# The last group of a fused kernel in two halves of 256 tokens

## The chip, the cores and the metric

One core of a Trainium2 chip runs the kernel. The metric is the device time of one execution in microseconds, as the median of several runs. The core has a matrix engine (TensorE, PE in the profile), VectorE (DVE), ScalarE (ACT), GpSimd (POOL) and SyncE (SP), which issues the DMAs. Each works through its own list of instructions in order, and semaphores tie the lists together. TensorE writes to eight PSUM banks of 128 x 512 f32.

## The reference

Three layers follow each other: a linear attention with decaying state, an MLP with a gate, and a soft mixture of 8 experts with 4 slots each.

```python
y[:, :, t] = r_t @ (state + u*k_t (x) v_t); state = w_t*state + k_t (x) v_t    # (4, 8, 768, 48)
x = y as (3072, 384)
h = x @ w_in                                    # (3072, 2048)
x = (h * clip(h + 3, 0, 6) / 6) @ w_out         # (3072, 384)
logits = x @ phi                                # (3072, 32)
d = exp(logits - max over tokens) / (sum over tokens)
slot_input = d.T @ x                            # 32 slots, 4 for each expert
slot_out[e] = relu(slot_input[e] @ w1[e]) @ w2[e]     # 384 -> 1024 -> 384
c = exp(logits - max over slots) / (sum over slots)
out = c @ slot_out                              # (3072, 384)
```

## The kernel before

**Units and steps.** A unit is one chunk of 128 tokens of one batch; four units (one chunk of all batches, 512 tokens) are a group, and there are six groups. The loop runs over `STEPS` = 96 steps: step s computes ff tile i = s % 16 (128 of 2048 hidden columns) of group g = s // 16, while the attention of the next group runs in the same steps. Its last unit is finished before step 80, where the last group (g = 5) starts.

**A step.** TensorE computes hid = w_in tile x tokens in nine matmuls, as f16 high and low parts (`mlp`, L603: three per 128 rows of the model). ScalarE makes relu (`relu_step`, L1493), VectorE the gated tile (`gate`, L1072) and then its transpose in 32 x 32 blocks, which goes to the ring in SBUF (`turn_gated`, L1088). Two hid banks alternate, so step s waits for gate s - 2.

**Logits.** x is never formed. `w_phi` = w_out @ phi is made early, and the logits of a group come from `add_logits` (L655), four ff tiles at a time, in four column groups of TensorE; a 128 x 128 matmul with `fold` then adds the four partial sums. In the last group `add_last_logits` (L669) does it for two halves of 256 tokens in two banks (`last_l`), after steps 85, 89, 93 and behind the last one.

**Softmax over tokens.** It is kept online. After each group come the maximum and its comparison with the running one (`group_maximum` L1107, `last_maximum` L1124), the weights by Exp (`weigh`, L1515), their 32 x 32 transposes (`turn_weight`), the sum, and alpha, the factor for what was summed so far. In `gather_slots` (L712) TensorE multiplies the weights with the ring: 64 matmuls in 32 x 32 tiles, in four rounds r, into four banks. `add_slots` (L1158) adds the result to `acc`, with alpha. For the last group there is no `add_slots`: `fold_earlier` and `fold_last` (L822, L827) sum `acc` and the last gather in PSUM, with alpha and the inverse sum as factors in small matrices, after VectorE and ScalarE have copied the gather's banks to SBUF (`dg_last`).

**The tail.** Behind the last step stand, in this order on TensorE: the last logits with transposes of c (`turn_c`) between them, the two folds of logits, natural logits, two filler matmuls (`stay_warm`), the gather, the fold, w_out (`apply_w_out`), the slots' transposes, and then the experts. The first expert group needs w1 of experts 0 to 3, the second of 4 to 7. c is computed for groups 0 to 4 during the last group, and for the last group in the tail.

**Loads.** SP issues the experts' weights in a fixed order, each behind the wait for the place in SBUF that it overwrites: w1 of experts 5 and 6 into `w_split`, as steps no longer need the w_in tiles (L443 to L455), of expert 7 into `gated`, and w2 of experts 0 and 1 into the ring after the last gather (L461).

## Time and profile before

| | us |
|---|---|
| median of three runs | 408.07 (407.99 to 408.35) |
| profiled execution | 409.01, span 406.3 |

| engine | busy us | share of the span |
|---|---|---|
| TensorE | 391.6 | 96% |
| VectorE | 329.2 | 81% |
| ScalarE | 208.1 | 51% |
| GpSimd | 210.5 | 52% |

The span is what the profiler saw between the first and the last instruction; the execution's own time has 2.7 us more around it. The busy share is an average over attention, MLP, tail and experts, and says little about any one of them. Times in rows are microseconds from the span's start. A matmul's duration includes the drain of the array, so the distance between two starts is what one costs in a stream.

### The profile page before, as it was taken

The numbers are of one execution on the slowest core, as the hardware profiler recorded it, in microseconds if no ns is written. First come the engines' busy times: TensorE is split into PE (matmuls) and PEld (weight loads), VectorE is DVE, ScalarE is ACT, GpSimd is POOL, SyncE is SP. The second block draws the span as 40 slices with busy tenths as digits, with TensorE's granted clock in tenths as the row PEclk, the third lists the DMA queues.
The fourth block names the chain that finished last, engine by engine and source line by source line (L and its number), as shares of the span: only waits on it lengthen the run. The fifth ranks groups of instructions, "written<-read, shape, count | busy, mean of one in ns | idle before, by whom it ended". The sixth has DMA issues, their size and how long they took to land.

```text
span 406.3 us, 10112 instructions
## 1 busy us (share of the span) xinstructions
PE 391.6 (96%) x3977; PEld 210.1 (52%) x3977; DVE 329.2 (81%) x536; ACT 208.1 (51%) x449; POOL 210.5 (52%) x200
## 2 busy tenths in 40 slices
PE   8999999999999999999999999999999999999981
PEld 3885555555455555555555555455544434543430
DVE  7997899898989898989989998999866986661251
ACT  3576488774555658365655556654433334321151
POOL 2444786878567677657776578865840012010000
PEclk9999999999999999999999999999999999999996
DMA  8999422468133134304430331241007199779929
GB/s 236 338 407 328 137 67 63 126 235 294 39 128 106 27 124 128 113 20 126 128 115 15 128 114 63 81 128 60 2 2 311 54 423 377 224 298 412 388 112 356
DMA packets 16543, 69.37 MB, mean 171 GB/s; under 512 B 2160, under 2 KB 3184, under 8 KB 14832
## 3 DMA queue, kind: packets, MB, share of 16 engines
q1 hardware_dynamic: 16496, 68.73, 47.9%
q8 instruction: 31, 0.51, 0.5%
q14 instruction: 16, 0.13, 0.1%
HBM read 64.00 MB, written 4.72 MB: 169 GB/s over the span
## 4 chain that ended last, share of the span: by engine, by line
PE 74%; DVE 10%; issue 6%; ACT 5%; DMA 2%; POOL 0%; SPq 0%; DVEq 0%; POOLq 0%; ACTq 0%
PE hid L617 13%; PE hid L619 12%; PE hid L618 12%; PE l_ps L665 5%; PE sc_ps L501 4%; PE l_ps L728 3%; PE hid L887 3%; PE inc_ps L530 2%; PE y_ps L600 2%; DVE gated L1076 1%; ACT relu L1495 1%; PE hid L868 1%; PE k_ps L511 1%; PE sc_ps L868 1%; PE y_ps L576 1%
## 5 line engine op out<-in xcount | busy, mean ns | idle before, releaser
L617 PE MATMUL hid<-x_split,w_split 128*128 128x512 f16 x285 | 108.3, 380 | 0.3 <-DVE gated L1076 0.3
L619 PE MATMUL hid<-x_split,w_split 128*128 128x512 f16 x285 | 108.0, 379 | 0.0
L618 PE MATMUL hid<-x_split,w_split 128*128 128x512 f16 x285 | 108.0, 379 | 0.0
L1495 ACT ACTIVATE relu<-hid,three 128x512 f32<-128x512 f32 x95 | 65.1, 685 | 82.2 <-PE hid L619 81.7
L1076 DVE SCALAR_TENSOR_TENSOR gated<-relu,hid 128x512 f32<-128x512 f32 x95 | 64.4, 678 | 24.3 <-ACT relu L1495 23.9
L1097 DVE STREAM_TRANSPOSE ring<-gated 128x512 f32<-128x512 f32 x96 | 68.2, 711 | 3.2
L1701 POOL TENSOR_TENSOR att<-att 128x1024 f16<-128x1024 f32 x20 | 40.2, 2011 | 39.7 <-ACT att L1383 39.7
L617 PEld LDWEIGHTS hid<-x_split,w_split 128*128 128x128 f16 x285 | 27.7, 97 | 36.7 <-issue 6.3
L619 PEld LDWEIGHTS hid<-x_split,w_split 128*128 128x128 f16 x285 | 27.8, 98 | 33.7
L1710 POOL TENSOR_TENSOR att<-att 112x512 f32<-112x512 f32 x21 | 25.5, 1215 | 36.5 <-DVE att L976 26.9
L618 PEld LDWEIGHTS hid<-x_split,w_split 128*128 128x128 f16 x285 | 27.8, 98 | 24.7
L1451 ACT ACTIVATE x_split<-y_ps 128x384 f16<-128x384 f32 x24 | 11.8, 490 | 38.1 <-PE y_ps L600 38.1
L501 PEld LDWEIGHTS sc_ps<-att 48*128 48x128 f32 x384 | 23.3, 187 | 9.4 <-issue 7.2
L501 PE MATMUL sc_ps<-att 48*128 48x128 f32 x384 | 27.9, 284 | 0.0
L1383 ACT ACTIVATE att<-att 128x1024 f16<-128x1024 f32 x20 | 21.2, 1058 | 11.8 <-DVE att L1017 10.7
L728 PE MATMUL sc_ps<-ring,soft 32*32 32x512 f32 x384 | 26.1, 598 | 0.0
L728 PE MATMUL k_ps<-ring,soft 32*32 32x512 f32 x192 | 25.7, 598 | 0.0
L1722 POOL TENSOR_TENSOR att<-att 112x512 f32<-112x512 f32 x19 | 23.1, 1215 | 3.0 <-DVE att L997 3.0
L1017 DVE TENSOR_TENSOR att<-sc_ps,mask 128x1024 f32<-128x1024 f32 x19 | 22.7, 1195 | 0.2 <-issue 0.2
L1668 POOL TENSOR_TENSOR att<-att 128x384 f32<-128x384 f32 x20 | 20.9, 1047 | 1.6
L665 PE MATMUL l_ps<-gated,w_phi 128*32 128x512 f32 x160 | 21.3, 605 | 0.0
L589 PE MATMUL y_ps<-att 128*128 128x48 f16 x160 | 21.0, 185 | 0.0
(302 smaller groups left out, 865.8 us busy)
## 6 DMA issues: line engine op xcount, KB each, us to landing
att<-nat_dram SPq DMA_DIRECT2D x20, 576.0 KB, 4.1
att<-rkT_dram SPq DMA_DIRECT2D x22, 448.0 KB, 5.6
att<-wT_dram SPq DMA_DIRECT2D x22, 226.2 KB, 4.6
att<-w_dram SPq DMA_DIRECT2D x3, 1536.0 KB, 9.6
out_dram<-w_split SPq DMA_DIRECT2D x11, 384.0 KB, 3.9
att<-w_dram SPq DMA_DIRECT2D x5, 768.0 KB, 10.4
stage<-w_in_dram SPq DMA_DIRECT2D x2, 1536.0 KB, 13.9
ring<-w_outT_dram SPq DMA_DIRECT2D x1, 3072.0 KB, 15.8
```

The costliest lines, as they stand in the source:

```text
L501: last = pe.matmul(sc_bank[j][:, cols], k_dec[n % 2][rows, cols], r_dec_of(n)[rows, cols], start=True, stop=True)
L617: pe.matmul(hid[s % 2][:], high, x_high, start=(q == 0), stop=False)
L618: pe.matmul(hid[s % 2][:], high, x_low, start=False, stop=False)
L619: last = pe.matmul(hid[s % 2][:], low, x_high, start=False, stop=(q == KT - 1))
L665: pe.matmul(l_ps[SLOTS * c:SLOTS * (c + 1), :], w_phi[:, i * SLOTS:(i + 1) * SLOTS], gated_tile(g * FT + i), start=(m == 0), stop=(m == 3) ...
L728: ins = pe.matmul(dg_bank_of(g, a)[SLOTS * c:SLOTS * (c + 1), :], weight_T[SLOTS * a:SLOTS * (a + 1), b * SLOTS:(b + 1) * SLOTS], ring_gro ...
L1076: nc.vector.scalar_tensor_tensor(gated_tile(s), relu_tile(s), 6.0 * GATE, hid[s % 2][:], ALU.min, ALU.mult).then_inc(gated_done, 1)
L1097: nc.vector.transpose(ring_tile(s), gated_tile(s)).then_inc(gated_turned, 1)
L1495: nc.scalar.activation(relu_tile(s), hid[s % 2][:], ACT.Relu, bias=three[:], scale=GATE / H_SCALE)\
L1701: nc.gpsimd.tensor_tensor(scores_lo, scores, scores_hi, ALU.subtract).then_inc(scores_lo_done, 1)
L1710: nc.gpsimd.tensor_tensor(dst, keys, decay, ALU.mult).then_inc(k_dec_done, 1)
L1722: nc.gpsimd.tensor_tensor(dst, receptance, decay, ALU.mult).then_inc(r_dec_done, 1)
```

## The change

The last group's 16 steps are cut another way. Step 80 + j no longer holds one ff tile of 512 tokens but two ff tiles of 256 tokens: steps 80 to 87 do all 16 tiles of the first 256 tokens, steps 88 to 95 those of the second. Each half has its own round of the online softmax, so there are seven rounds instead of six. Part by part:

- TensorE: 18 matmuls of 256 columns a step (`half_tile`), and in the last step two tiles in two banks.
- Logits come in eight pieces ("pairs") of four matmuls, behind steps 84, 85, 87, 88, 90, 92, 94, and the last behind the last step. The first no longer waits for `acc_added`. The first half's logits are folded behind step 89.
- The first half's maximum, weights, transpose and sum (`half_maximum`, `weigh_half`, `turn_half_weight`, `add_half_sum`) stand in steps 90 and 91 of ScalarE and VectorE.
- The gather has two rounds for each half (`gather_half`), 64 matmuls as before. Round 0 of the first half stands between the two parts of the last pair of logits, round 1 behind the transposes of c, then the second half's two rounds into four other banks (`late_dg_bank`). It also waits for c's copy and the copied logits.
- The first half's gather is copied to `dg_half`, 128 x 512 in four copies. The fold has three terms: `acc` by both alphas, the first half by the second alpha, and the last half by one (`fold_first_half` is new). The inverse of the sum is applied at the copy of `slot_part`.
- `turn_c(0)` moves behind w_out, its copy behind the slots' copies. The fillers on `k_ps` and two behind w_out go. The last group's part of c (`c_exp(1)` and what VectorE does for it) moves behind the fold.
- turn_x, high_x and low_x of the last unit move behind the matmuls, relu and gate of step 78; step 80 waits for two units' x, step 88 for all four.
- SP: w1 of expert 5 waits for step 91 instead of 87; that of experts 6 and 7 comes in three pieces each, later by some steps; w2 of expert 0 waits for the first half's gather, that of expert 1 for the end of the fold.

```diff
...
+LAST = STEPS - FT
+HALF_STEPS = FT // 2
+GH = GT // 2
...
+        dg_half = [ring[:, 6 * GT:7 * GT], ring[:, 7 * GT:8 * GT], ring[:, 16 * GT:17 * GT], spare[:, 1152:1152 + GT]]
...
+        late_dg_bank = [y_ps[:, :], inc_ps[:, :], hid[0][:, :], hid[1][:, :]]
+        fold_bank = sc_bank
+        c_bank = [sc_bank[0], hid[0], sc_bank[1]]
...
+        LAST_LOGITS = {4: 0, 5: 1, 7: 2, 8: 3, 10: 4, 12: 5, 14: 6}
+        def logits_of(s):
+            return 4 * (s // 4 + 1) if s < LAST else LAST + 4 * ((s - LAST) // 2 + 1)
...
-            sp.wait_ge(hid_ready, STEPS - FT // 2)
+            sp.wait_ge(hid_ready, STEPS - FT // 4)
...
+            for part in range(3):
+                cols = slice(w_free[part], w_free[part + 1])
+                sp.wait_ge(*((hid_ready, STEPS - 2), (hid_ready, STEPS - 1), (late_hid_ready, 1))[part])
+                sp.dma_start(w1_place[6][:, cols], w1[6][:, cols]).then_inc(w1_in[1], 16)
...
+            sp.dma_start(w2_place[0], w2[0]).then_inc(w2_in[0], 16)
+            sp.wait_ge(slots_folded, 8)
+            sp.dma_start(w2_place[1], w2[1]).then_inc(w2_in[0], 16)
...
+            def half_tile(to, i, half):
+                tokens = (EARLIER, LATER)[half]
+                for q in range(KT):
+                    high, low = w16[:, i, 0, q, :], w16[:, i, 1, q, :]
+                    x_high, x_low = (x16[:, (C - 1) % 2, a, q, tokens] for a in range(2))
+                    pe.matmul(to, high, x_high, start=(q == 0), stop=False, skip_group_check=True)
+                    pe.matmul(to, high, x_low, start=False, stop=False, skip_group_check=True)
+                    last = pe.matmul(to, low, x_high, start=False, stop=(q == KT - 1), skip_group_check=True)
+                return last
...
+                if s >= LAST:
+                    half, pair = divmod(i, HALF_STEPS)
+                    for t in range(2):
+                        last = half_tile(hid[s % 2][:, t * GH:(t + 1) * GH], 2 * pair + t, half)
...
+            def add_last_logits(pair, tiles):
+                half, m = divmod(pair, 4)
+                if pair == 0:
                     pe.wait_ge(folded_copied, C - 1)
-                for half in halves:
-                    pe.wait_ge(gated_done, (C - 1) * FT + 4 * m + 4)
-                    if m == 3 and half:
+                if pair == 4:
+                    pe.wait_ge(x_lo_done, UNITS)
+                for c in tiles:
+                    i, s = 4 * m + c, LAST + 2 * pair + c // 2
+                    pe.wait_ge(gated_done, s + 1)
+                    if i == FT - 1 and half:
                         pe.wait_ge(late_gated_done, 1)
-                    for c in range(4):
-                        i = 4 * m + c
-                        ins = pe.matmul(last_l[half][SLOTS * c:SLOTS * (c + 1), :], w_phi[:, i * SLOTS:(i + 1) * SLOTS],
-                                        gated_tile((C - 1) * FT + i)[:, (EARLIER, LATER)[half]], start=(m == 0),
-                                        stop=(m == 3), skip_group_check=True)
-                        if m == 3 and half:
-                            ins.then_inc(late_l_ready, 1)
-                        elif m == 3 or half:
-                            ins.then_inc(l_ready, 1)
+                    pe.matmul(last_l[half][SLOTS * c:SLOTS * (c + 1), :], w_phi[:, i * SLOTS:(i + 1) * SLOTS],
+                              gated_tile(s)[:, (EARLIER, LATER)[c % 2]], start=(m == 0), stop=(m == 3),
+                              skip_group_check=True).then_inc(l_ready, 1)
...
+            def gather_half(half, r):
+                if r == 0:
+                    pe.wait_ge(gated_turned, LAST + HALF_STEPS * (half + 1))
+                    pe.wait_ge(weight_turned, C + half)
+                    pe.wait_ge(acc_added, 4 * (C - 1))
+                    if half:
+                        pe.wait_ge(logits_done, C)
+                        pe.wait_ge(cT_done, 1)
+                for a in range(4):
+                    for c in range(4):
+                        b = 4 * r + c
+                        at = (half * HALF_STEPS + b) * SLOTS
+                        ins = pe.matmul((dg_bank, late_dg_bank)[half][a][SLOTS * c:SLOTS * (c + 1), :],
+                                        weight_T[SLOTS * a:SLOTS * (a + 1), at:at + SLOTS],
+                                        ring_half(half, a)[:, :, b, :], start=(r == 0), stop=(r == 1),
+                                        skip_group_check=True)
+                        if r == 1:
+                            ins.then_inc(dg_ready, 1)
...
+                if s >= LAST and i in LAST_LOGITS:
+                    add_last_logits(LAST_LOGITS[i], range(4))
+                if s == LAST + HALF_STEPS + 1:
...
+            add_last_logits(7, (0, 1))
+            gather_half(0, 0)
+            add_last_logits(7, (2, 3))
+            last_natural_logits(0)
+            fold_last_logits(1)
+            last_natural_logits(1)
+            pe.wait_ge(c_lo_done, 1)
+            pe.wait_ge(c_hi_done, 2)
+            turn_c(1)
+            gather_half(0, 1)
+            for r in range(2):
+                gather_half(1, r)
+            pe.wait_ge(fold_scales_done, 2)
+            for q in dg_half_copied:
+                pe.wait_ge(q, 2)
+            pe.wait_ge(w_out_in, 16)
             for half in range(2):
                 for a in range(4):
                     fold_earlier(a, half)
-            pe.wait_ge(logits_done, C)
-            pe.wait_ge(w_out_in, 16)
-            for half in range(2):
+                for a in range(4):
+                    fold_first_half(a, half)
                 for a in range(4):
                     fold_last(a, half)
-            stay_warm(1, y_ps)
+            stay_warm(1, k_ps)
...
-            stay_warm(2, y_ps)
+            turn_c(0, 0, 5)
...
+            turn_c(0, 5, 8)
...
+            half_maximum(1)
+            copy_cT(1)
+            turn_half_weight(1)
+            sum_half_weight(1)
+            dve.wait_ge(alpha_done, C)
+            nc.vector.tensor_scalar(fold_half[:], fold32, late_alpha, None, ALU.mult).then_inc(fold_scales_done, 1)
+            dve.wait_ge(fold_scales_done, 1)
+            nc.vector.tensor_scalar(fold_acc, fold_half[:], alpha, None, ALU.mult).then_inc(fold_scales_done, 1)
+            dve.wait_ge(dg_ready, 16 * C)
+            for a in (1, 3):
+                nc.vector.tensor_copy(dg_half[a], dg_bank[a]).then_inc(dg_half_copied[0], 1)
+            for half in (EARLIER, LATER):
+                for a in (1, 3):
+                    dve.wait_ge(dg_ready, 16 * C + 4 * a + 4)
+                    nc.vector.tensor_copy(dg_last[a][:, half], late_dg_bank[a][:, half]).then_inc(dg_copied[0], 1)
+            for half in range(2):
+                dve.wait_ge(slots_folded, 4 * half + 4)
+                nc.vector.transpose(dgT[:, 8 * half:8 * half + 8, :].rearrange("p i s -> p (i s)"),
+                                    fold_bank[half][:, EARLIER]).then_inc(dgT_done, 1)
+            add_half_sum(1)
+            dve.wait_ge(run_sum_done, C + 1)
+            then(nc.vector.tensor_scalar(run_sum, run_sum, 1e-9, None, ALU.add))
+            nc.vector.reciprocal(run_sum, run_sum).then_inc(sum_inv_done, 1)
...
+            copy_half_parts(1)
+            weigh_half(1)
+            copy_logits(C - 1)
+            scale_earlier(1)
+            act.wait_ge(dg_ready, 16 * C)
+            for a in (0, 2):
+                nc.scalar.activation(dg_half[a], dg_bank[a], ACT.Copy).then_inc(dg_half_copied[1], 1)
+            act.wait_ge(group_sum_done, C)
             for half in (EARLIER, LATER):
                 for a in (0, 2):
+                    act.wait_ge(dg_ready, 16 * C + 4 * a + 4)
+                    nc.scalar.activation(dg_last[a][:, half], late_dg_bank[a][:, half], ACT.Copy).then_inc(dg_copied[1], 1)
+            c_exp(1)
+            act.wait_ge(sum_inv_done, 1)
...
+                nc.scalar.activation(slot_part[:, cols], inc_ps[:, cols], ACT.Copy, scale=run_sum).then_inc(slot_part_done, 1)
...
```

## Rows read from the trace of the kernel before

**Rows 1.** The page, part 2: granted TensorE clock in 40 slices, in tenths.

```profile
PEclk9999999999999999999999999999999999999996
```

**Rows 2.** The chain that ended last, 326 us on: start, us, what.

```profile
326.80 0.61 DVE gated L1076
327.45 0.39 PE hid L617
...
354.37 0.63 PE l_ps L728 x4
...
358.82 1.00 PE hid L824 x16
...
361.24 2.72 PE inc_ps L837 x32
...
365.30 5.34 PE hid L868 x48
370.64 2.58 PE sc_ps L868 x24
```

**Rows 3.** Stages: length, busy us of PE, PEld, DVE, ACT, POOL, clock, DMA share.

```profile
327.40:349.10 21.70, 21.65 (x131) 10.27 (x131) 15.25 (x25) 8.56 (x13) 4.10 (x4) 1.00 0.90 358
349.10:354.30 5.20, 4.89 (x48) 3.07 (x46) 3.64 (x10) 2.35 (x7) 0.00 (x0) 1.00 0.71 246
```

**Rows 4.** Timeline at a place with logits: start, us, engine, line, operation.

```profile
335.02 0.38 PE L619 MATMUL hid<-x_split,w_split 128*128 128x512 f16 x1
...
335.33 0.64 PE L679 MATMUL l_ps<-gated,w_phi 128*32 128x256 f32 x8
...
335.78 0.61 PE L679 MATMUL y_ps<-gated,w_phi 128*32 128x256 f32 x8
...
336.33 0.39 PE L617 MATMUL hid<-x_split,w_split 128*128 128x512 f16 x1
```

**Rows 5.** The same timeline, first and last matmul of the last step.

```profile
347.16 0.27 PE L629 MATMUL hid<-x_split,w_split 128*128 128x256 f16 x1
...
349.01 0.27 PE L631 MATMUL inc_ps<-x_split,w_split 128*128 128x256 f16 x1
```

**Rows 6.** The same timeline, tail.

```profile
349.83 0.42 DVE L1084 SCALAR_TENSOR_TENSOR gated<-relu,inc_ps 128x256 f32<-128x256 f32 x1
...
350.40 0.64 PE L679 MATMUL y_ps<-gated,w_phi 128*32 128x256 f32 x8
...
351.73 0.65 PE L689 MATMUL y_ps<-soft,fold 128*128 128x256 f32 x2
...
352.22 0.61 PE L707 MATMUL hid<-ident,spare 128*96 128x128 f16 x8
...
352.42 0.42 DVE L1131 TENSOR_REDUCE stats<-y_ps 128x1 f32<-128x256 f32 x1
...
352.66 1.03 PE L701 MATMUL inc_ps<-fold,soft 128*128 128x32 f32 x8
...
353.20 0.47 ACT L1523 ACTIVATE soft<-l_ps,stats 128x256 f32<-128x256 f32 x1 [1.66 <-DVE stats L1134]
...
353.78 0.77 DVE L1146 STREAM_TRANSPOSE soft<-soft 128x256 f32<-128x256 f32 x2 [0.61 <-ACT soft L1523]
...
355.29 0.68 DVE L1188 COPY att<-hid 96x1024 f16<-96x1024 f16 x1
```

**Rows 7.** Groups, 321 to 349.2: count | busy, mean ns | idle before, releaser.

```profile
L1495 ACT ACTIVATE relu<-hid,three 128x512 f32<-128x512 f32 x11 | 7.6, 689 | 20.4 <-PE hid L619 20.4
...
L1097 DVE STREAM_TRANSPOSE ring<-gated 128x512 f32<-128x512 f32 x12 | 8.5, 712 | 0.4
L1076 DVE SCALAR_TENSOR_TENSOR gated<-relu,hid 128x512 f32<-128x512 f32 x11 | 7.5, 679 | 5.9 <-ACT relu L1495 5.9
```

**Rows 8.** The DMA issue of line 444: start, and us from issue to landing.

```profile
L444 SPq DMA_DIRECT2D w_split<-w_dram x1: 328/328/328, 331.5 to 331.5; - x1
...
DMA to landing us min/median/max: 13.0/13.0/13.0
```

More of the change, by code:

```diff
@@ L153, in ring_group, with ring_half @@
             return rows.rearrange("p (k b i) -> p k b i", k=FT, b=FT)
+        def ring_half(half, a):
+            rows = ring[SLOTS * a:SLOTS * (a + 1), half * HALF_STEPS * GT:(half + 1) * HALF_STEPS * GT]
+            return rows.rearrange("p (k b i) -> p k b i", k=FT, b=HALF_STEPS)
         def gated_tile(s):
@@ L613, in mlp @@
                     pe.wait_ge(gated_done, s - 1)
-                for q in range(KT):
-                    high, low = w16[:, i, 0, q, :], w16[:, i, 1, q, :]
-                    x_high, x_low = x16[:, g % 2, 0, q, :], x16[:, g % 2, 1, q, :]
-                    pe.matmul(hid[s % 2][:], high, x_high, start=(q == 0), stop=False)
-                    pe.matmul(hid[s % 2][:], high, x_low, start=False, stop=False)
-                    last = pe.matmul(hid[s % 2][:], low, x_high, start=False, stop=(q == KT - 1))
+                if s >= LAST:
+                    half, pair = divmod(i, HALF_STEPS)
+                    for t in range(2):
+                        last = half_tile(hid[s % 2][:, t * GH:(t + 1) * GH], 2 * pair + t, half)
+                else:
+                    for q in range(KT):
+                        high, low = w16[:, i, 0, q, :], w16[:, i, 1, q, :]
+                        x_high, x_low = x16[:, g % 2, 0, q, :], x16[:, g % 2, 1, q, :]
+                        pe.matmul(hid[s % 2][:], high, x_high, start=(q == 0), stop=False)
+                        pe.matmul(hid[s % 2][:], high, x_low, start=False, stop=False)
+                        last = pe.matmul(hid[s % 2][:], low, x_high, start=False, stop=(q == KT - 1))
                 last.then_inc(hid_ready, 1)
@@ L624, in last_mlp @@
                 pe.wait_ge(state_added, LAST_INC - B)
-                for half, tokens in enumerate((EARLIER, LATER)):
-                    for q in range(KT):
-                        high, low = w16[:, FT - 1, 0, q, :], w16[:, FT - 1, 1, q, :]
-                        x_high, x_low = (x16[:, (C - 1) % 2, a, q, tokens] for a in range(2))
-                        pe.matmul(last_hid[half], high, x_high, start=(q == 0), stop=False)
-                        pe.matmul(last_hid[half], high, x_low, start=False, stop=False)
-                        last = pe.matmul(last_hid[half], low, x_high, start=False, stop=(q == KT - 1))
-                    last.then_inc((hid_ready, late_hid_ready)[half], 1)
+                for t in range(2):
+                    half_tile(last_hid[t], FT - 2 + t, 1).then_inc((hid_ready, late_hid_ready)[t], 1)
             def weigh_phi(q):
@@ L760, in _ @@
                     stay_warm(2, hid[0])
-            for s in range(END):
+            for s in range(STEPS):
                 n, phase = unit_of(s)
                 g, i = divmod(s, FT)
-                if phase == 1 and n > B + 1 and is_unit(n - 1):
+                if phase == 1 and B + 1 < n < UNITS:
                     turn_x(n - 1)
@@ L772, in _ @@
                     last_mlp()
+                if phase == 1 and n == UNITS:
+                    turn_x(n - 1)
                 if s == 0:
@@ L1221, in _ @@
             scan_prefix(B + 1)
-            for s in range(END):
+            for s in range(STEPS):
                 n, phase = unit_of(s)
@@ L1310, in _ @@
                     turn_gated(s)
+                if phase == 1 and n == UNITS:
+                    low_x(n - 1)
                 if s == STEPS - 1:
@@ L1322, in _ @@
                 .then_inc(c_sub_done, 1)
-            for half in (EARLIER, LATER):
-                for a in (1, 3):
-                    dve.wait_ge(dg_ready, 16 * (C - 1) + 4 * a + 4)
-                    nc.vector.tensor_copy(dg_last[a][:, half], dg_bank[a][:, half]).then_inc(dg_copied[0], 1)
-            for half in range(2):
-                dve.wait_ge(slots_folded, 4 * half + 4)
-                nc.vector.transpose(dgT[:, 8 * half:8 * half + 8, :].rearrange("p i s -> p (i s)"),
-                                    hid[half][:, EARLIER]).then_inc(dgT_done, 1)
             c_inverse(1)
@@ L1340, in _ @@
                     .then_inc(slots_done, 1)
+            copy_cT(0)
             dve.wait_ge(c_hi_done, 4)
@@ L1573, in _ @@
             high_scores(B)
-            for s in range(END):
+            for s in range(STEPS):
                 n, phase = unit_of(s)
@@ L1608, in _ @@
                         last_relu(half)
+                if phase == 1 and n == UNITS:
+                    high_x(n - 1)
                 if s == 0:
@@ L1768, in _ @@
             diag_values(B)
-            for s in range(END):
+            for s in range(STEPS):
                 n, phase = unit_of(s)
```

216 lines of the change are left out of this document (94 added, 122 removed).

## The prediction, made before the changed kernel was timed

> **What bounds the kernel now.** I read the page's clock line first, then the chain of waits, a table of stages, the timeline and the DMA issues. TensorE's granted clock is full (2.4 GHz) in every slice but the last [rows 1], so nothing can come from the clock in the stretch at issue. The chain [rows 2] runs from VectorE's gate that ends at 327.4 us into TensorE's matmuls, and from there through the second gather (354.37), the fold (358.82), w_out (361.24) to the expert weights (365.30). In the table of stages [rows 3] TensorE is busy 21.65 of 21.70 us until the last hid matmul, and 4.89 of 5.20 in the tail of small dependent operations behind it. The reader is to see two things: the last group's steps have no idle time in TensorE to fill, and the waits of the tail are already filled, with 16 c transposes, natural logits and two fillers. The change moves work from the second stretch to the first and takes part of the filling elsewhere.
>
> **The anchor.** Until 327.45 both kernels should agree. Step 86 waits for gate 84, which VectorE issues behind the earlier group's additions [rows 2]; those don't change. By then the old order has issued two pieces of logits (both halves of m = 0) and the new one two as well (pairs 0 and 1). The slightly longer steps before this point hide in the same wait: 0, up to 0.2 were the cover gone.
>
> **Steps 86 to 95.** A step is nine 512-column matmuls, 0.216 us each, 1.94 us. In 256-column pieces the trace shows 18 in the last step: 17 distances from 347.16 to 349.01 [rows 5] are 0.109 each, so 1.96 a step. Ten steps: +0.2 (bounds 0 and 0.4, if 36 TensorE instructions a step should not keep that pace throughout).
>
> Logit pieces: the last hid matmul before such a place starts at 335.02 and has issued at 335.24; the two pieces start at 335.33 and 335.78, the next hid matmul at 336.33 [rows 4]. A piece of four matmuls is 0.45, and each interruption of the f16 stream costs 0.19 more. Before there were two places with two pieces (2 x 1.09 = 2.18), now five with one (5 x 0.64 = 3.20): +1.02. The fold of the first half (0.50 by the distance from 351.73 to the next work at 352.22 [rows 6], with its interruption 0.65; bounds 0.4 and 0.8) now stands in the stream too: +0.65.
>
> Waits: a gate costs 0.69 on ScalarE and 0.68 on VectorE behind its step [rows 7], less than the next step's 1.96. The half's softmax puts on VectorE a maximum 0.42 with its lowering 0.2, a transpose 0.39, a sum of about 0.42 and an addition 0.2 (1.7 us in all [rows 6]) ahead of gates 90 and 91; a gate plus a ring transpose leave 0.6 to 1.2 us of each step. Gate 90 comes, by adding these up from the end of step 89, just before step 92 is ready; gate 91 comes 0.3 after pair 5 asks for it. +0.3 (bounds 0 and 1.7, the whole softmax). Sum of the loop: 0.2 + 1.0 + 0.65 + 0.3 = **+2.15**.
>
> At this place a rule of the Trainium skill speaks for the change. By "TensorE: Matmul & The Clock Gate" (Part 2, What happens when you issue a matmul, and Architectural detail), TensorE draws weight loads ahead of running matmuls, and 32x32 sub-arrays can compute while others still load. By it an interruption would cost nothing, and the sum would be 1.1 less (five times 0.19 and the fold's 0.15). The trace disagrees for these shapes, 0.19 per place, and that row is used.
>
> **From the last hid matmul (E) to the fold.** Before, E is 349.12 and the fold starts at E+9.7 by the chain [rows 2]. The links [rows 6]: last gate E+0.7 to 1.13, second piece of logits E+1.28, second fold E+2.6, its maximum E+3.3, exponential E+4.1, first transposed weights and gather E+5.25, gather 4.45.
>
> After: half of pair 7 needs only step 94 and starts at E+0.1. The first of the gather's four rounds follows (4.45 / 4 = 1.1), so the other half of pair 7 starts at E+1.7 instead of 1.28: +0.4. The round is thus not free. It carries on: copy, fold E+3.05, maximum E+3.75, exponential E+4.55, done E+5.0. Meanwhile TensorE does the half's natural logits (half of 1.03), c's eight transposes (0.6) until E+4.6, then round 1 of the first half until E+5.7. On VectorE the copy of c (0.68) now stands in front of the transposed weights, E+4.7 to 5.4, so the weights are turned at E+5.8, half of 0.77 later. Two rounds, 2.2 us, follow: E+8.05. VectorE then still has the sum, two small scales (0.25 each, by the 0.21 of a one-column operation and its distance) and two 128x512 copies of the first half's gather (0.7 each, as a gate or ring transpose [rows 7]); 5.8 + 0.42 + 0.5 + 1.4 gives E+8.1, so the fold starts at E+8.25. Against E+9.65 that is **-1.4**. Bounds: -2.4 if neither the first round nor c's copy delays the chain, -0.8 if TensorE's pieces are interrupted at 0.2 more each.
>
> Removed here: the two fillers on k_ps and c(0)'s transposes, which lay in waits; worth 0 now, and TensorE stays occupied by the gather in their place.
>
> **Fold, w_out, slots.** The fold had four groups of four (earlier and last, two halves), now six: the earlier accumulator, the first half and the last each with its own scale. Beside the eight copies of the banks the old one went from 358.82 to 361.24 [rows 2]. Two groups more at 0.45 are +0.9, of which 0.2 hide while the copies are late: **+0.7** (bounds 0 and 1.0). The inverse of the sum moves from the fold to the copy of slot_part; VectorE has it ready some 1.5 us before w_out ends: 0 (up to 0.2). Five of c(0)'s transposes take the place of two fillers; the other three stand between the slots and the experts' first matmul: **+0.15** (0 to 0.3; eight take 0.61 [rows 6]). c's maximum and exponential on VectorE and ScalarE come later, but their user is far on: 0.
>
> **Loads.** SP's queue now waits for step 91 before the load of expert 5, which had been issued at 331.5 and landed 13.0 later [rows 8]; it goes to about 341.8. The last w1 piece is issued near 353.5. Its user, the second expert group, starts at 370.64 before [rows 2] and later now. Even at 13.0 it lands at 366.5: 0. The load of w2's expert 0 goes 2.5 us earlier, that of expert 1 some 3 later; before, neither delayed TensorE, which is continuous from 365.3 on in the chain.
>
> **Sum.** 2.15 - 1.4 + 0.7 + 0.15 = +1.6 us. The profiled execution took 409.01 (span 406.3 and 2.7 around it) and becomes 410.6. The median of the runs lies 0.94 below that execution; I add to the median: 408.07 + 1.6 = **409.7**.
>
> **Rivals.**
> A, no change: the chain is covered whole: the round in front of pair 7 delays nothing (-0.4), c's copy doesn't hold the weights (-0.4), the first half's fold runs while the last banks are copied (-0.45). 408.4. For it: all three are reorderings of work beside copies. Against: TensorE has one order, and in it each stands ahead of what is waited for. The same time, 408.6, comes out if the interruptions of the stream cost nothing (1.1 less), and this case holds both. That second way is the one that the rule of the Trainium skill cited above would give.
> B, faster: the pieces in the loop run beside the f16 stream. Place: the five logit pieces and the fold in steps 87 to 94. With each at 0.22 instead of 0.64 (and 0.65) the loop loses 5 x 0.42 + 0.43 = 2.5 us, and the time is 407.2. It decides from 0.38 per piece (six pieces then give back the 1.6). For it: a piece uses 32 columns per matmul, and the clock and engine would allow it. Against: 0.45 per piece in every place in the trace.
> C, VectorE becomes the bound of steps 88 to 93: c's inverse, the half's maximum, transpose and sums all reach TensorE through the gates, 1.7 more. 411.4. For it: TensorE has two hid banks only, and a late gate is a stall. Against: 5.9 us of waits for ScalarE in front of the gates [rows 7].
> D, the late loads hold the second expert group. It needs a landing after 372, 18 us after the issue; each us beyond is a us of time. Nothing near it in the rows: at 2 us, 411.7.
>
> **How the numbers follow.** Forecast 0.52, A 0.18, B 0.15, C 0.13, D 0.02. The predicted time is the forecast's, 409.7; its own range, with its terms at half their bounds, is 408.7 to 410.8. To leave no more than 2 in 10 out the range takes A, C's near part and the edge of B: 407.3 to 411.3. A difference of 0.2% (0.8 us) is what a measurement tells from none. Faster: B, 0.15. Same, 407.25 to 408.9: A and the forecast's low edge, 0.20. Slower: 0.65.
>
> **What would show it.** In the changed trace: step 86 starts at 327.4 to 327.6; the distance over a logit piece is 0.64; the last hid matmul ends at 351.3; pair 5 waits 0.3 for VectorE; the first round stands before the last logits; the copy of c stands between the maximum and the weights' transpose; the fold starts near 359.5, w_out near 362.6, the experts near 367.0. After that all is shifted alike. It is wrong if pieces cost under 0.4, if the hid stream ends before 350.3, or if gather to w_out starts before 361.2.

## The result: 410.0 us, 0.5% slower

| | before | after |
|---|---|---|
| median of 17 executions | 408.19 us | 410.0 us |
| span of the profiled execution | 406.3 us | 408.3 us |

The ratio of the times is 1.0049, 95% interval 1.0029 to 1.007. One execution further down (of the kernel before with more TensorE instructions: 500.79 us, at a granted clock of 0.752) was slow as a whole and is left out of its median and ratio. The forecast was 409.7, range 407.3 to 411.3. By the spans the kernel lost 2.0 us. The 2.7 us around the span that the prediction took from the profiled execution of before was unusual: of after it is 1.7, and also 1.7 in the variants of before below. It cancels in the forecast, which adds to the median.

The clock line of the page is digit for digit that of [rows 1], so the two traces can be laid over each other. First the chain of after, the pieces that answer to [rows 2] and the end: start, us, what.

```profile
326.69 0.60 DVE gated L1121
327.35 0.28 PE hid L619
...
356.46 0.63 PE y_ps L765 x4
...
358.98 0.57 PE sc_ps L849 x8
...
362.03 2.84 PE inc_ps L866 x32
...
366.48 5.29 PE hid L913 x48
371.77 2.58 PE sc_ps L913 x24
...
392.60 0.34 PE k_ps L983
392.96 3.39 DVE w_split L1423 x7
396.35 3.43 DMA out_dram<-w_split
```

Step 86 starts 0.1 earlier, the fold 0.16 later, w_out 0.79 and the experts 1.18 later (1.13 in the timeline, where a piece isn't cut at the end of the one before it). All of this is before 367, and it is +1.2 only. The rest of the 2.0 us must come behind it.

The lengths of the stages, from the start of each to the start of the next (first matmul of step 86, last hid matmul, fold, w_out, transposes of the slots, first expert matmul, first output matmul, end of the span), in us:

| | 86 at | to last hid | to fold | to w_out | to slots | to experts | to output | to end |
|---|---|---|---|---|---|---|---|---|
| before | 327.45 | 21.56 | 9.74 | 2.42 | 3.26 | 0.85 | 26.19 | 14.83 |
| after | 327.35 | 23.42 | 8.14 | 3.05 | 3.41 | 1.04 | 26.19 | 15.70 |
| difference | -0.10 | +1.86 | -1.60 | +0.63 | +0.15 | +0.19 | 0 | +0.87 |

The differences add up to +2.00, the difference of the spans. The last column is the surprise: the change doesn't touch a line of the output stage. Of before it starts at this piece of the chain:

```profile
391.47 0.34 PE k_ps L938
```

The stages of the change, length, busy us of PE, PEld, DVE, ACT, POOL, clock, DMA share and GB/s, in the view of [rows 3]:

```profile
327.30:350.90 23.60, 23.55 (x222) 18.27 (x222) 16.68 (x30) 9.46 (x16) 3.41 (x3) 1.00 0.82 324
350.90:358.90 8.00, 7.89 (x156) 3.90 (x154) 5.44 (x14) 2.77 (x7) 0.00 (x0) 1.00 0.97 341
```

TensorE has no idle time in either: what was added to the loop is paid whole, and the tail is now one block of TensorE's work. The timeline at a piece of logits, at the fold of the first half and at pair 5 (start, us, engine, line, operation) answers to [rows 4]:

```profile
331.18 0.27 PE L621 MATMUL hid<-x_split,w_split 128*128 128x256 f16 x1
331.38 0.64 PE L702 MATMUL l_ps<-gated,w_phi 128*32 128x256 f32 x8
331.95 0.28 PE L619 MATMUL hid<-x_split,w_split 128*128 128x256 f16 x1
...
336.46 0.27 PE L621 MATMUL hid<-x_split,w_split 128*128 128x256 f16 x1
336.57 0.60 PE L708 MATMUL l_ps<-soft,fold 128*128 128x256 f32 x2
337.00 0.27 PE L619 MATMUL hid<-x_split,w_split 128*128 128x256 f16 x1
...
343.46 0.27 PE L621 MATMUL hid<-x_split,w_split 128*128 128x256 f16 x1
343.67 0.71 PE L702 MATMUL y_ps<-gated,w_phi 128*32 128x256 f32 x8
344.30 0.28 PE L619 MATMUL hid<-x_split,w_split 128*128 128x256 f16 x1
```

From start to start a hid matmul is 0.11. So a piece costs 331.95 - 331.18 - 0.11 = 0.66, the fold 0.54 - 0.11 = 0.43, and pair 5 0.84 - 0.11 = 0.73, 0.07 above the others: its wait for gate 91. The tail, which answers to [rows 6]:

```profile
350.77 0.27 PE L621 MATMUL inc_ps<-x_split,w_split 128*128 128x256 f16 x1
350.98 0.63 PE L702 MATMUL y_ps<-gated,w_phi 128*32 128x256 f32 x4
351.53 0.63 PE L765 MATMUL l_ps<-ring,soft 32*32 32x512 f32 x4
...
352.63 0.62 PE L702 MATMUL y_ps<-gated,w_phi 128*32 128x256 f32 x4
...
353.76 0.70 PE L708 MATMUL y_ps<-soft,fold 128*128 128x256 f32 x2
...
354.57 0.42 DVE L1173 TENSOR_REDUCE stats<-y_ps 128x1 f32<-128x256 f32 x1 [1.75 <-PE y_ps L708]
...
355.27 0.47 ACT L1589 ACTIVATE soft<-y_ps,stats 128x256 f32<-128x256 f32 x1 [1.56 <-DVE stats L1145]
...
355.32 0.69 DVE L1239 COPY att<-hid 96x1024 f16<-96x1024 f16 x1
355.93 0.43 DVE L1181 STREAM_TRANSPOSE soft<-soft 128x256 f32<-128x256 f32 x1
```

With the end of the last hid matmul at E = 350.88 the second piece stands at E+1.75, the fold at E+2.9, the maximum at E+3.7, the exponential at E+4.4: the predicted order, each up to 0.17 ahead of the predicted time or 0.05 behind. c's copy starts with the exponential and ends at 356.01, 0.26 ahead of its predicted end. The exponential ends at 355.74 and the transpose of the weights starts at 355.93, so the copy holds it by 0.1 (in [rows 6], without a copy there, 0.11 lay between the two) and the weights are turned at E+5.5, predicted 5.8.

The output stage, SyncE's issues of after (start, us, engine, line, operation):

```profile
393.55 1.74 SPq L492 DMA_DIRECT2D out_dram<-w_split  x2
395.39 0.87 SPq L494 DMA_DIRECT2D out_dram<-w_split  x2
```

and of before:

```profile
392.42 0.82 SPq L481 DMA_DIRECT2D out_dram<-w_split  x2
393.34 2.48 SPq L483 DMA_DIRECT2D out_dram<-w_split  x4
```

The first two stores come 1.13 later, as all the rest, but their pair of issues takes 1.74 instead of 0.82 us: 0.9 us, the whole loss of this stage. In the same moment a packet of another queue shows in the DMA view of after (queue, kind: packets, MB, share), 392 to 396.5 us; the view of before from 389 to 396 has no such line. The second line is the same queue over the whole execution of after:

```profile
q8 instruction: 1, 0.02, 1.7%
q8 instruction: 33, 0.54, 0.6%
```

Such a packet is thus nothing rare: 33 of them, one in 12 us, and 31 in before. The trace of after has six issues of SyncE that take more than 1 us (at 113.2, 196.8, 239.6, 323.0, 352.0 and 393.9), and each of the six overlaps one of the 33 packets; seven other issues overlap a packet and take 0.33 to 0.5. Only the last of the six stands where the end of the kernel waits for it.

### The profile page after: what moved, and what is told of

It reads as the page before. It is cut to its first block, busy times and chain, and to the rows that moved or that the text cites. A ratio compares the mean times of both kernels' runs of the same rounds, so it can differ in the third digit from the quotient of the medians.

```text
span 408.3 us, 10424 instructions
## 1 busy us (share of the span) xinstructions
PE 393.0 (96%) x4124; PEld 222.3 (54%) x4124; DVE 330.8 (81%) x540; ACT 209.1 (51%) x452; POOL 210.5 (52%) x200
## 4 chain that ended last, share of the span: by engine, by line
PE 75%; DVE 9%; issue 6%; ACT 5%; DMA 2%; POOL 0%; SPq 0%; DVEq 0%; ACTq 0%; POOLq 0%
PE hid L645 11%; PE hid L646 10%; PE hid L647 10%; PE l_ps L687 5%; PE sc_ps L512 4%; PE hid L932 3%; PE inc_ps L541 2%; PE l_ps L746 2%; PE y_ps L611 2%; PE hid L619 2%; PE hid L621 2%; PE hid L620 2%; DVE gated L1121 1%; ACT relu L1554 1%; PE k_ps L522 1%
## 5 line engine op out<-in xcount | busy, mean ns | idle before, releaser
L645 PE MATMUL hid<-x_split,w_split 128*128 128x512 f16 x240 | 91.2, 380 | 0.0
L647 PE MATMUL hid<-x_split,w_split 128*128 128x512 f16 x240 | 90.9, 379 | 0.0
L646 PE MATMUL hid<-x_split,w_split 128*128 128x512 f16 x240 | 90.9, 379 | 0.0
L645 PEld LDWEIGHTS hid<-x_split,w_split 128*128 128x128 f16 x240 | 23.3, 97 | 29.4 <-issue 5.4
L647 PEld LDWEIGHTS hid<-x_split,w_split 128*128 128x128 f16 x240 | 23.4, 98 | 28.4
L646 PEld LDWEIGHTS hid<-x_split,w_split 128*128 128x128 f16 x240 | 23.4, 98 | 19.8
L619 PE MATMUL hid<-x_split,w_split 128*128 128x256 f16 x93 | 25.4, 274 | 0.2 <-DVE gated L1121 0.2
L621 PE MATMUL hid<-x_split,w_split 128*128 128x256 f16 x93 | 25.3, 273 | 0.0
L620 PE MATMUL hid<-x_split,w_split 128*128 128x256 f16 x93 | 25.3, 273 | 0.0
L746 PE MATMUL sc_ps<-ring,soft 32*32 32x512 f32 x320 | 21.8, 598 | 0.0
```

Source lines behind the costliest of these rows:

```text
L619: pe.matmul(to, high, x_high, start=(q == 0), stop=False, skip_group_check=True)
L620: pe.matmul(to, high, x_low, start=False, stop=False, skip_group_check=True)
L621: last = pe.matmul(to, low, x_high, start=False, stop=(q == KT - 1), skip_group_check=True)
L645: pe.matmul(hid[s % 2][:], high, x_high, start=(q == 0), stop=False)
L646: pe.matmul(hid[s % 2][:], high, x_low, start=False, stop=False)
L647: last = pe.matmul(hid[s % 2][:], low, x_high, start=False, stop=(q == KT - 1))
```

## The experiments

All ratios are to the kernel before, with the 95% interval. Stage lengths come from each run's profile, against the table above.

### The last logits in pairs of pieces

To see whether the interruptions cost what the prediction says: three places in the stream fewer, against the gates that the single pieces might be hiding.

```
-LAST_LOGITS = {4: 0, 5: 1, 7: 2, 8: 3, 10: 4, 12: 5, 14: 6}
+LAST_LOGITS = {5: (0, 1), 8: (2, 3), 12: (4, 5), 14: (6,)}
 ...
```

> The changed kernel with its logit pieces two at a time: pairs 0 and 1 behind step 85, 2 and 3 behind 88, 4 and 5 behind 92, pair 6 as before. Theory (each interruption of the f16 stream costs 0.19 us): two interruptions less behind the anchor, and the small wait of pair 5 (0.1) may stay: 0.4 us faster than the changed kernel, so about 1.4 us above the kernel before. Rival (the pieces cost only their own passes, or run beside the stream): no change, within 0.1 us of the changed kernel.

Measured: 410.58 us, ratio 1.0066 (1.004 to 1.0092); the loop takes 24.03 instead of 23.42, all other stages keep their lengths. The expectation missed in sign. VectorE, and GpSimd's one operation there, in this variant:

```profile
342.59 1.06 DVE L1191 SCALAR_TENSOR_TENSOR stats<-stats 128x1 f32<-128x1 f32 x1
343.57 0.67 DVE L1122 SCALAR_TENSOR_TENSOR gated<-relu,hid 128x512 f32<-128x512 f32 x1
342.23 1.40 POOL L1890 TENSOR_TENSOR spare<-logits,spare 128x640 f16<-128x640 f32 x1 [5.86 <-ACT spare L1616]
```

The same one-column operation in after:

```profile
342.87 0.22 DVE L1190 SCALAR_TENSOR_TENSOR stats<-stats 128x1 f32<-128x1 f32 x1
```

TensorE's pairs 4 and 5 in the variant:

```profile
343.10 0.27 PE L621 MATMUL hid<-x_split,w_split 128*128 128x256 f16 x1
343.30 1.62 PE L702 MATMUL y_ps<-gated,w_phi 128*32 128x256 f32 x16
344.86 0.28 PE L619 MATMUL hid<-x_split,w_split 128*128 128x256 f16 x1
```

The place costs 1.76 - 0.11 = 1.65, where two places of single pieces cost 1.4: the second piece waits for the gate that starts at 343.57. The first joined place has no such wait, and costs what the theory says: its last hid matmul starts at 333.10 and the next one at 334.30, so 1.20 - 0.11 = 1.09, 0.23 less than two single pieces of 0.66. Step 92 starts 0.59 late behind gate 90. These three (-0.23, +0.26, +0.59) are the +0.61 of the loop.

So rival C is partly true, but the two waits have different causes. Gate 90 waits for its relu, which stands on ScalarE behind the half's exponential (339.22 to 339.69); with a single piece behind step 90, as in after, step 92 asks for gate 90 only when it has ended (341.47, the step starts at 341.57). Gate 91 is late by the addition to the running sum, one column, which took 1.06 us instead of 0.22. It ended at 343.65, within 0.02 of the end of GpSimd's operation, which in after starts only at 343.20, behind that addition. That GpSimd held it is the likely reading and was not tested. The softmax of the half is hidden in after by 0.1 us. It is hidden, not free.

### The kernel before with its pieces split

The interruption by itself: the same eight pieces of logits, three of them (m = 0, 1, 2 of the second half) moved to places of their own behind steps 86, 90 and 94.

```
-                            add_last_logits(i // 4 - 1, (0, 1))
+                            add_last_logits(i // 4 - 1, (0,))
+                if g == C - 1 and i in (6, 10, 14):
+                    add_last_logits(i // 4 - 1, (1,))
```

> The kernel before, with the second half's logits of m = 0, 1 and 2 one step later than the first half's (behind steps 86, 90, 94), nothing else. Theory: m = 0's second piece leaves the covered stretch and costs 0.64 us, m = 1 and 2 are one more interruption each (0.19): 1.0 us slower than before. Rival (a piece runs beside the stream): 0 to 0.2 us slower.

Measured: 409.23 us, ratio 1.0038 (1.0012 to 1.0064). The loop is 22.72 against 21.56, +1.16, with the same stages behind. The first place in the timeline:

```profile
329.39 0.38 PE L619 MATMUL hid<-x_split,w_split 128*128 128x512 f16 x1
329.70 0.64 PE L679 MATMUL y_ps<-gated,w_phi 128*32 128x256 f32 x8
330.28 0.39 PE L617 MATMUL hid<-x_split,w_split 128*128 128x512 f16 x1
```

330.28 - 329.39 - 0.216 = 0.67 for a single piece; two together are 1.09 [rows 4]. The other two places share the remaining 0.49, 0.25 for each interruption. The largest term of the loop stands without any other part of the change, and rival B (pieces beside the stream) is out. So is the second way of rival A: the rule of the Trainium skill cited there ("TensorE: Matmul & The Clock Gate", Part 2), by which the interruption would be hidden by weight loads drawn ahead, isn't what these shapes show, with 0.67 for a piece alone and 1.09 for two.

### The first half's first round later

The round that stands ahead of the last logits, moved behind the small operations.

```
-            gather_half(0, 0)
 ...
+            gather_half(0, 0)
             gather_half(0, 1)
```

> The changed kernel with round 0 of the first half's gather moved from between the two parts of the last pair of logits to just ahead of round 1. Theory: the round delays the chain of the last softmax by 0.4 us, but it also uses TensorE there; moved, the weights come 0.4 us earlier and TensorE is 0.6 us late for them instead: the last gather starts within 0.3 us of where it did, 0 to 0.3 us slower than the changed kernel. Rival (the round was free where it stood): about 1.1 us slower.

Measured: 411.78 us, ratio 1.0101 (1.0058 to 1.0144). From the last hid matmul to the fold it is 10.03 instead of 8.14: +1.9, more than either theory allows. The second fold and the weights came 0.54 earlier, as expected; then TensorE stands still inside the gather:

```profile
358.42 0.59 PE L765 MATMUL inc_ps<-ring,soft 32*32 32x512 f32 x1
359.75 0.62 PE L765 MATMUL inc_ps<-ring,soft 32*32 32x512 f32 x3 [0.74 <-issue]
```

"issue" is idle time for which the profile has no releaser, and the DMA view of 356.5 to 358 has a packet of the instruction queue again:

```profile
q8 instruction: 1, 0.02, 4.2%
```

Two unexplained delays, both beside a packet of that queue. The next four runs look for what it is.

### More instructions on TensorE, in after and in before

The kernel's first ten filler matmuls (512 columns) become 40 of 128, the same columns with some 60 more TensorE instructions; nothing else changes. If TensorE's code is fetched in blocks, every later boundary falls earlier in the work.

```
-            keep_awake(10)
+            for _ in range(40):
+                pe.matmul(hid[0][:, 0:128], warm[:, 0:P], warm[:, P:P + 128], ...)
```

> The changed kernel; ten filler matmuls of 512 columns at the very start become forty of 128 (the same stream, 60 more instructions in TensorE's list). Theory (a load of TensorE's code falls on the first stores because of how many instructions its list holds, and costs 0.9 us there): the load moves some 60 instructions earlier, into the experts, the output stage goes from 15.7 back to 14.8 us, and the kernel is 0.9 us faster than the changed one. Rival (the load is SyncE's, or the delay comes from SyncE's own waits): no change.

In before the same with 38 fillers of 134 columns (+56 instructions):

> The kernel before with ten fillers at the start as 38 of 134 columns, 56 more instructions in TensorE's list, so that the load of code that lay behind the end falls where the changed kernel has it. Theory (TensorE's code): the output stage goes from 14.8 to 15.7 us and the kernel is 0.9 us slower than before. Rival (SyncE's code or the change's own order): no change.

Measured, after with the padding: 411.8 us, ratio 1.0071 (1.0042 to 1.01); before with it: 410.71, 1.0068 (1.0044 to 1.0092). The totals can't be read for this purpose: the expected 0.9 us less in after isn't in its median, as the runs spread widely (after from 409.10 to 413.99, with four of them within 409.10 to 409.35; before from 409.24 up), and the profiles show one early slice, in the attention, with a lower granted clock. The clock line of after with the padding:

```profile
PEclk9999699999999999999999999999999999999997
```

The stages from step 86 on have the full clock and can be read. SyncE's issues in the same profile:

```profile
398.15 0.82 SPq L492 DMA_DIRECT2D out_dram<-w_split  x2
```

and in before with the padding:

```profile
397.17 1.64 SPq L481 DMA_DIRECT2D out_dram<-w_split  x2
```

The long issue has gone from after (output stage 14.90, was 15.70) and come to before (15.58, was 14.83), and the packet moved with it: in after from 393.65 to 391.81, 6.3 us ahead of the first store's issue, and in before to 397.13, just ahead of the second. The delay depends on where TensorE's list stands at that moment, and so on how many instructions it has in all, not on what they do. In before the gather also became longer with the padding, 10.37 instead of 9.74. Packets of that queue lie in it both with and without the padding, so that this is one more such delay is not shown.

### More instructions on SyncE

The rival is SyncE's own list, since it is SyncE that is slow: 24 more waits on it that are already met.

```
+            for _ in range(24):
+                sp.wait_ge(x_turned, UNITS)
```

> The changed kernel with 24 more waits (long satisfied) in SyncE's list ahead of the weights' loads. Theory (TensorE's code): the second store is still issued 0.9 us late, no change against the changed kernel. Rival (SyncE's code): the late issue moves elsewhere and the output stage goes back to 14.8 us, 0.9 us faster.

Measured: 410.02 us, ratio 1.0045 (1.0023 to 1.0067); the output stage is 15.75, and the issues are as slow as in after:

```profile
393.89 1.79 SPq L494 DMA_DIRECT2D out_dram<-w_split  x2
```

The packet is where it was (393.99, was 393.65, in an execution 0.3 us late as a whole), while all packets moved with the instructions added to TensorE. So the queue follows TensorE's list; that it carries this list's instructions is inferred from that and from its name in the view. Why such a fetch holds SyncE's issue isn't shown by any run.

### The round later, with the padding

80 fillers of 64 columns instead of the ten, to take the boundary out of the gather of the variant above.

> The kernel with round 0 of the first half's gather moved, which came out 1.9 us slower than the changed kernel in the tail and showed TensorE idle for 1.2 us inside the gather, with a load of code just ahead of it. Here the ten fillers at the start are 80 of 64 columns (140 more instructions in TensorE's list), so the load comes before the gather. Theory (the idle time is the load of code): from the last hid matmul to the fold 8.7 us instead of 10.0 (8.1 in the changed kernel). Rival (the order of the gather itself costs it): 10.0 as before.

Measured: 412.2 us (lowest 409.64), ratio 1.0074 (1.0035 to 1.0113), with as wide a spread; its profile is one with an undisturbed clock, span 408.6. From hid to fold it is 8.63; TensorE has no idle time in the gather, and the output stage is 14.86. So 1.4 of the 1.9 us went with the padding, and moving the round costs 0.5: the kernel that the change makes has it in the better place. That the 1.4 was a fetch is likely, not certain: a packet still lies in the gather (358.89), and there it leaves no gap.

### Without the fold of the first half

The eight matmuls that add the first half into the fold are left out, and its share is missing from the output.

```
-                    fold_first_half(a, half)
-                for a in range(4):
```

> The changed kernel without the eight matmuls that fold the first half's gather (its slots lack that half). Theory: TensorE bounds the fold, two groups of four at 0.43 us; 0.2 of it hides behind the copies: 0.6 to 0.7 us faster than the changed kernel. Rival (the copies of the banks bound the fold): no change.

Measured: 410.4 us, ratio 1.0074 (1.0044 to 1.0104). Fold to w_out is 2.55 instead of 3.05: the extra group costs 0.5 of the 0.63. The time did not fall: the median is 0.4 us above that of after, against an expected 0.6 less. In the profile the output stage took 16.14, for reasons of its own. The first two issues of the stores take 0.82 again, but a packet of the instruction queue comes at 402.6 beside an issue of 1.18, the last store needs 1.2 us more from its issue to the end than in before and after, and from 399.7 to 403.1 the granted clock was 0.5 (1.2 GHz). How these share in the loss isn't separated. This profile is also 5 us late before step 86, with 6.8 us at the clock of 0.5, so only its stages count.

### The turn of c ahead of the copy, and a constant scale

Three of c(0)'s transposes moved ahead of the copies of slot_part, and these copies scale by a constant instead of the sum in SBUF, so the output is scaled wrongly.

```
-            turn_c(0, 5, 8)      (behind the slots)
+            turn_c(0, 5, 8)      (behind apply_w1(0, 0))
-    nc.scalar.activation(slot_part[:, cols], inc_ps[:, cols], ACT.Copy, scale=run_sum)
+    nc.scalar.activation(slot_part[:, cols], inc_ps[:, cols], ACT.Copy, scale=1e-3)
```

> The changed kernel with the three last transposes of c(0) behind the experts' first half group instead of ahead of it, and a constant in place of the inverse sum as the scale of slot_part's copies (its slots are scaled wrongly). Theory: of the 0.4 us that the way from w_out to the experts grew, the transposes hold 0.15 and the scale taken from SBUF, which made the three copies 0.88 instead of 0.61 us, 0.25: 0.4 us faster than the changed kernel. Rival (the way is bound by VectorE's copies of the slots, behind its work on c): 0.1 us at most.

Measured: 410.13 us, ratio 1.0056 (1.0035 to 1.0077). w_out to experts is 4.18 instead of 4.45 (-0.27), and the experts take 26.62 instead of 26.19 (+0.43), since the transposes now stand in their stream. The time is within 0.2 of that of after (410.0), where 0.4 less was expected. ScalarE's row of after for the copies is

```profile
364.95 0.88 ACT L1715 ACTIVATE acc<-inc_ps,stats 128x128 f32<-128x128 f32 x3 [1.29 <-PE inc_ps L866]
```

of this variant

```profile
364.70 0.62 ACT L1715 ACTIVATE acc<-inc_ps 128x128 f32<-128x128 f32 x3 [1.29 <-PE inc_ps L866]
```

and of before

```profile
364.10 0.61 ACT L1633 ACTIVATE acc<-inc_ps 128x128 f32<-128x128 f32 x3 [4.18 <-PE inc_ps L837]
```

Three copies with a scale read from SBUF take 0.27 longer than three plain ones, but they overlap TensorE's slots: from w_out to the last of these it is 3.93 in after, 3.79 in this variant and 3.70 in before. So the scale holds the chain by 0.14. From there to the experts it is 0.52, 0.39 and 0.41: the three transposes hold it by 0.13. Of the +0.34 the two explain 0.27, 0.07 stays open, and nothing is to be had by shifting the transposes.

### The kernel before, with c's work on group 4 later

By the anchor's theory step 86 waits for gate 84 behind VectorE's work for group 4 [rows 2]. In this variant of before the turn of group 4's logits and c's maximum, which precede that gate, come behind gate 85, and the exponential a step later.

```
-                        if g == C - 1:
-                            turn_logits(g - 1)
 ...
-                if s == STEPS - 12:
-                    ... (maximum of c's first part)
 ...
+                if s == STEPS - 11:
+                    turn_logits(C - 2)
+                    ... (maximum of c's first part)
 ...
-                if s == STEPS - 10:
+                if s == STEPS - 9:
```

> The kernel before; VectorE's turn of group 4's logits and the maximum for c (1.2 and 0.8 us) move from ahead of gate 84 to behind gate 85, and the exponential of c one step later. Theory (VectorE's list sets the start of step 86, the anchor of the prediction, and TensorE waits some 0.5 us in front of it): step 86 starts at 326.9 instead of 327.45 and the kernel is 0.4 to 0.5 us faster than before. Rival (TensorE's own list sets step 86): no change.

Measured: 407.54 us, ratio 0.9987 (0.9952 to 1.0022); not decided by the time. It was run again:

> The kernel before with the turn of group 4's logits and c's maximum behind step 85 and its exponential one step later; the same kernel as the run whose interval (0.9952 to 1.0022) left open whether the time falls. Anchor theory (the start of step 86 is set by group 4's last work, and all later stages keep their lengths): 407.6 to 407.9 where the kernel before takes 408.1 to 408.3, ratio 0.9988; step 86 at 326.9. Rival (what is gained ahead of step 86 is lost elsewhere in the time, only the profile's stages hide it): ratio 1.000 or above.

Measured: 407.44 us against 408.19, ratio 0.9963 (0.9932 to 0.9994); the span is 405.7. Its median is below that of both kernels. Its chain at that place:

```profile
325.95 0.57 PE l_ps L679 x8
326.52 0.43 PE y_ps L679 x8
326.95 0.32 PE hid L617
```

Step 86 starts at 326.9 instead of 327.45, straight behind TensorE's own logits and no longer behind VectorE; all later stages are within 0.03 of before's. The gain is the whole of that wait, 0.55 us, and it lies in a place that the change left alone.

## Why the prediction was right

The total is off by 0.3 us. By the terms it is less exact, and that it came so close is in part luck: four terms were too high by 0.1 to 0.2 each, two too low by 0.1 and 0.2, and one that was put at nothing was 0.87:

| term | predicted | measured |
|---|---|---|
| anchor | 0 | -0.10 |
| steps in 256-column pieces | +0.2 | +0.2 |
| five pieces instead of two pairs | +1.02 | +1.1 |
| fold of the first half | +0.65 | +0.43 |
| waits for gates | +0.3 | +0.1 |
| last hid to fold | -1.4 | -1.60 |
| fold to w_out | +0.7 | +0.63 |
| w_out to experts | +0.15 | +0.34 |
| output stage | 0 | +0.87 |
| sum | +1.6 | +2.0 |

- **The loop.** The working was right: ten steps of 18 matmuls at 0.109, five pieces at 0.66, each with an interruption of the stream. The piece was also measured outside the change (+1.16, for two interruptions more and a piece more behind the anchor). The fold was put 0.22 too high: it takes 0.43 altogether, with nothing added for the interruption, where 0.50 and 0.15 were predicted. Of the terms for waits, 0.3 was the wait of pair 5, which was 0.07; the paired variant shows that the gates are nevertheless only just early enough. Rival C's price was also summed wrongly: its 1.7 contains the 0.3 that the forecast already holds, so it stood for 411.1 and not 411.4.
- **The tail.** The order predicted is the order seen. The round is not free (predicted 0.4, and the second piece is at E+1.75 as against 1.28), and the variant with the round moved agrees: its second fold comes 0.54 earlier. The step that was mis-sized is c's copy: it was to hold the weights' transpose by 0.4, and held it by 0.1. The weights come 0.3 sooner for it, and the fold 0.2. In this leg rival A was nearly right.
- **Fold to w_out.** +0.63; 0.5 of it goes with the group of the first half. That it was not hidden beside the copies decides against rival A's third leg.
- **w_out to experts.** "0 (up to 0.2)" for the inverse of the sum held: the copies with a scale from SBUF are 0.27 longer, of which 0.14 is on the chain. The three transposes are 0.13 (predicted 0.15). What exceeds the prediction is that both were to cost 0.15 together, and 0.07 that no run explains.
- **The output stage.** "After that all is shifted alike" is the step that failed: +0.87. The change gives TensorE some 290 instructions more (147 matmuls with their weight loads, in the traces), and with this a packet of the instruction queue fell on the issues of the first stores. It comes from the length of the list and not from the work that was moved: 56 instructions more make the kernel before lose 0.75 there too. Without it the change costs +1.1 us, and the time would have been about 409.1, an estimate from 410.0 less 0.87. The sum of +1.6 was thus 0.5 too high for the moved work itself.

**What to carry to other kernels.** Before work is moved into another engine's waits, ask whether that engine has any in the receiving stretch: TensorE was busy 21.65 of 21.70 us there, and all that was put in was paid, with 0.2 us more for each interruption of the stream. What gets shorter in the tail (1.6 us here) must be set against that whole price, 1.86 in the loop and 1 behind the gather. And the sum by stages over the full span is worth making even where the change touches nothing: here it found 0.87 us of lottery in the output stage, and the one gain to be had, in front of step 86.

## What the runs showed of the hardware

- A packet of the instruction queue can cost time, where something on the chain stands beside it: two issues of SyncE took 1.74 us instead of 0.82, in after and in three of its variants 1.7 to 1.8. A gap of TensorE in the gather (1.33 us between two starts) came behind such a packet and was gone when 140 instructions were added. The place moved with 56 and 60 instructions more on TensorE and not with 24 more on SyncE. Behind most of the 33 packets TensorE has no gap. So a comparison of two of these kernels whose lists differ in length can be off by about 1 us (0.87 and 0.75 here), and no repetition removes it.
- Four f32 matmuls of 256 columns in an f16 stream cost 0.66 us in one place of their own and 1.09 for two together, that is about 0.2 per interruption (0.23 in the paired variant, 0.25 in the split one). A single f32 fold on 128x128 weights cost 0.43, with no such addition.
- VectorE's one-column addition took 1.06 us instead of 0.22 when GpSimd's 1.40 us operation had started before it, and ended with it. One trace shows this.
- A copy of ScalarE of 128x128 with a scale from SBUF is about 0.29 apiece (0.88 for three), without one 0.20 (0.61).
- With the start's ten fillers replaced by more and shorter ones the runs spread over 4 us and more, and two of three profiles show a slice of the attention at a lower granted clock (0.984 and 0.987 over the span against 0.99). The fold variant, with the ten fillers as they were, has such a slice too (0.979), so whether the fillers do it is left open.
